# Attention's second scores computed by token: q as the stationary operand, other banks, two buffers of exponentials

### What does this kernel compute?

```python
batch, n_heads, seq, head_dim, n_pack = 8, 8, 576, 64, 32      # all float32
scale = 1.0 / np.sqrt(q.shape[-1])

def sm_attn(qq, kk, vv):
    s = scale * np.matmul(qq, kk.transpose(0, 1, 3, 2))
    s = s - np.max(s, axis=-1, keepdims=True)
    a = np.exp(s)
    a = a / (np.sum(a, axis=-1, keepdims=True) + 1e-09)
    return np.matmul(a, vv)
p_packed = sm_attn(p, k, v)                 # 32 packed rows for each head
out = sm_attn(q, p_packed, p_packed)        # every token against the 32 packed rows
...
x = moe(x)      # 4608 tokens, 512 -> 1536 -> 512, gated
x = moe2(x)     # 4608 tokens, 512 -> 2048 -> 512
```

### What does the change do?

The second scores are computed with a 128-token chunk of q as the stationary operand and the 32 packed rows moving. They come out with tokens on the partitions, so the copy to `lT` and `turn` are gone. The number of matmuls per batch in `s2` goes from 16 (288 moving columns each) to 40 (32 moving columns each); the records of the trace count every one of these float32 matmuls twice. The exponentials `a2` now have two buffers and the two head halves as outer axis. The last 64 tokens of both halves are stacked on 128 partitions, so the last unit is one 128x128 block instead of 64x256. The three difference steps of VectorE run one after another, `p1` comes before the scores of batch b+2, the packed rows' product `pk` before the first sum, and several PSUM banks change places.

```diff
-    l_ps = ps[:, 5:5 + NE, :]
+    l_ps, l_rest = ps[:, 0:NE, :], ps[:, 2, 0:P]
     ps = [ps[:, i, :] for i in range(8)]
-    L_BANKS = (0, 1, 2)
-    T2_BANKS = (0, 2, 2)
-    T1_BANKS = (7, 3, 4)
+    L_BANKS, L_REST_BANK = (0, 1), 2
+    T2_BANKS = (2, 6, 6)
+    T1_BANKS = (3, 5, 4)
     PK_BANK = 7
     X0_BANK = SS0_BANK = 1
-    M0_BANKS = ([ps[3], ps[4]], [ps[5], ps[6]])
+    M0_BANKS = ([ps[3], ps[4]], [ps[0], ps[1]])
...
+    def weights2(b, j):
+        if j == NU - 1:
+            return a2[b % 2][:, 0, NC - 1, :].rearrange("p (h k) -> p h k", k=NP)
+        return a2[b % 2][:, :, 2 * j:2 * j + 2, :].rearrange("p e c (g k) -> p e (c g) k", k=NP)
+    def heads2(t, j):
+        if j == NU - 1:
+            return t[:, 0, G * (NC - 1):G * NC]
+        return t[:, :, 2 * G * j:2 * G * j + 2 * G]
+    def spread2(t, j):
+        if j == NU - 1:
+            return heads2(t, j).unsqueeze(2).broadcast_to([P, G, NP])
+        return heads2(t, j).unsqueeze(3).broadcast_to([P, NE, 2 * G, NP])
...
-        def back_copy(b, half):
-            act.wait_ge(s2_done, 2 * b + half + 1)
-            nc.scalar.activation(lT[:, :, half * HALF:half * HALF + HALF], l_ps[:, :, 0:HALF],
-                                 ACT.Copy).then_inc(lT_done, 1)
         def back_exp(b, j):
-            cs, n = unit2(j)
             act.wait_ge(sub2_done, NU * b + j + 1)
-            e = a2[0:n, cs[0]:cs[-1] + 1, :]
+            e = weights2(b, j)
             nc.scalar.activation(e, e, ACT.Exp, scale=SCALE).then_inc(exp2_done, 1)
...
-            back_copy(b, 0)
             if b + 1 < B:
-                front_a1T(b + 1, 0)
-            back_copy(b, 1)
+                for i in range(3):
+                    front_a1T(b + 1, i)
             if b >= 1:
                 copy_aT(act, b - 1, 1, ps[T2_BANKS[1]])
             if b == B - 1:
                 scale.split_hi(act, 0, 0)
-            if b + 1 < B:
-                front_a1T(b + 1, 1)
-                front_a1T(b + 1, 2)
             if b >= 1:
                 copy_aT(act, b - 1, 2, ps[T2_BANKS[2]])
-            if b == B - 1:
-                chunk_hi(M0_AT[b])
             back_exp(b, 0)
             back_exp(b, 1)
+            if b in M0_AT:
+                chunk_hi(M0_AT[b])
+            back_exp(b, 2)
+            if b in X0_AT:
+                square(X0_AT[b][0])
+            if b + 1 < B:
+                front_pkT(b + 1)
             if b + 2 < B:
                 front_exp(b + 2)
-            if b in X0_AT:
-                square(X0_AT[b][0])
-            if b == B - 2:
-                chunk_hi(M0_AT[b])
             if b + 1 < B:
-                front_pkT(b + 1)
                 copy_aT(act, b, 0, ps[T2_BANKS[0]])
-            back_exp(b, 2)
             if b in X0_AT:
                 square(X0_AT[b][1])
...
-            cs, n = unit2(j)
-            k = len(cs) * H
-            dve.wait_ge(l_done, NU * b + j + 1)
-            x = ps[L_BANKS[j]][0:n, 0:k * NP].rearrange("p (h k) -> p h k", k=NP)
-            m = max2[0:n, cs[0]:cs[-1] + 1, :].rearrange("p c h -> p (c h)")
-            nc.vector.tensor_reduce(m, x, AX.X, ALU.max).then_inc(max2_done, 1)
+            dve.wait_ge(l_done, 2 * b + j // 2 + 1)
+            if j == NU - 1:
+                x = l_rest.rearrange("p (h k) -> p h k", k=NP)
+            else:
+                x = l_ps[:, :, 2 * P * j:2 * P * j + 2 * P].rearrange("p e (h k) -> p e h k", k=NP)
+            nc.vector.tensor_reduce(heads2(max2, j), x, AX.X, ALU.max).then_inc(max2_done, 1)
             dve.wait_ge(max2_done, NU * b + j + 1)
-            e = a2[0:n, cs[0]:cs[-1] + 1, :].rearrange("p c (h k) -> p (c h) k", k=NP)
-            nc.vector.tensor_tensor(e, x, m.unsqueeze(2).broadcast_to([n, k, NP]),
-                                    ALU.subtract).then_inc(sub2_done, 1)
+            nc.vector.tensor_tensor(weights2(b, j), x, spread2(max2, j), ALU.subtract).then_inc(sub2_done, 1)
...
-            back_sub(b, 0)
-            back_sub(b, 1)
-            if b == B - 1:
+            for j in range(NU):
+                back_sub(b, j)
+            if b + 1 < B:
+                front_pk(b + 1)
+            back_sum(b, 0)
+            if b in M0_AT:
                 chunk_lo(M0_AT[b])
-            back_sum(b, 0)
             if b + 2 < B:
                 front_max(b + 2)
             if b == SUM0_AT:
                 scale.mean(dve, 0, ps[SS0_BANK])
             if b == SCALE0_AT:
                 scale.inverse(dve, 0)
-            if b + 1 < B:
-                front_pk(b + 1)
-            back_sub(b, 2)
             back_sum(b, 1)
             back_sum(b, 2)
-            if b == B - 2:
-                chunk_lo(M0_AT[b])
...
-        def s2(b, half):
-            for g in range(G):
-                for e in range(NE):
-                    last = nc.tensor.matmul(ps[5 + e][NP * g:NP * g + NP, 0:HALF], pkT[D * e:D * e + D, g, :],
-                                            q_sb[b % 2][D * e:D * e + D, g, half * HALF:half * HALF + HALF],
-                                            start=True, stop=True)
-            last.then_inc(s2_done, 1)
-        def turn(b, j):
-            cs, n = unit2(j)
-            for i, c in enumerate(cs):
-                for e in range(NE):
-                    at = (i * NE + e) * P
-                    last = nc.tensor.transpose(ps[L_BANKS[j]][0:n, at:at + P], lT[:, e, c * P:c * P + n], ident[:, :])
-            last.then_inc(l_done, 1)
+        def s2(b):
+            for c in range(NC):
+                n, rest = chunk(c), c == NC - 1
+                if rest and b >= 1:
+                    pe.wait_ge(aT_done, NU * b - NU + 1)
+                for g in range(G):
+                    at = (0 if rest else c * P) + NP * g
+                    for e in range(NE):
+                        out = ps[L_REST_BANK][n * e:n * e + n] if rest else ps[L_BANKS[e]]
+                        last = nc.tensor.matmul(out[:, at:at + NP], q_sb[b % 2][D * e:D * e + D, g, c * P:c * P + n],
+                                                pkT[D * e:D * e + D, g, :], start=True, stop=True)
+                if c >= NC - 2:
+                    last.then_inc(l_done, 1)
...
-            pe.wait_ge(exp1_done, min(NE * b + 2 * NE, NE * B))
-            s2(b, 0)
+            if b >= 1:
+                pe.wait_ge(sub2_done, NU * b - 1)
+            if b - 1 in X0_AT:
+                pe.wait_ge(s.squared, X0_AT[b - 1][1] + 1)
+            if b == SCALE0_AT:
+                pe.wait_ge(s.mean_done, 1)
+            s2(b)
             if b + 1 < B:
                 t1(b + 1, 0)
-            pe.wait_ge(lT_done, 2 * b + 1)
-            if b >= 1:
-                pe.wait_ge(aT_done, NU * b - NU + 1)
-            turn(b, 0)
-            s2(b, 1)
+                t1(b + 1, 1)
+                t1_rest()
             if b >= 1:
                 transpose_a2(pe, b - 1, 1, ps[T2_BANKS[1]])
             if b + 1 < B:
-                t1(b + 1, 1)
-                t1_rest()
-            pe.wait_ge(lT_done, 2 * b + 2)
-            if b == SCALE0_AT:
-                pe.wait_ge(s.mean_done, 1)
-            turn(b, 1)
+                p1(b + 1)
             if b >= 1:
                 pe.wait_ge(aT_done, NU * b - NU + 2)
                 transpose_a2(pe, b - 1, 2, ps[T2_BANKS[2]])
             if b + 2 < B:
                 pe.wait_ge(a1T_done, 3 * b + 6)
+                if b >= 1:
+                    pe.wait_ge(aT_done, NU * b)
                 s1(b + 2)
             if b == SUM0_AT:
@@ -886,12 +883,11 @@
                 pe.wait_ge(s.pkg_in, 16)
                 if b + 1 < B:
                     pe.wait_ge(a1T_done, 3 * b + 6)
+                else:
+                    pe.wait_ge(sub2_done, NU * b + 2)
                 folded.up(pe, 0, M0_AT[b], M0_BANKS[M0_AT[b]])
-            if b >= 1:
-                pe.wait_ge(aT_done, NU * b)
-            turn(b, 2)
             if b + 1 < B:
-                p1(b + 1)
                 if b in X0_AT:
                     pe.wait_ge(s.a_in[0], 16)
                     pe.wait_ge(s.pk_in, 16)
@@ -899,9 +895,14 @@
                     pe.wait_ge(sub2_done, NU * b + 2)
                     x(X0_AT[b][0])
                 tp(b + 1)
+                pe.wait_ge(sub2_done, NU * b + NU)
                 transpose_a2(pe, b, 0, ps[T2_BANKS[0]])
                 if b in X0_AT:
                     x(X0_AT[b][1])
+            else:
+                pe.wait_ge(aT_done, NU * b)
```

More of the change, by code:

```diff
@@ L411, in two @@
         return [sem(f"{name}{i}") for i in range(2)]
-    (q0, k0, v0, a1, a1T, lT, p_sb, pk, pkT, pkg) = s.map.row(
+    (q0, k0, v0, a1, a1T, a2_even, p_sb, pk, pkT, pkg) = s.map.row(
         s.map.THIRD, ("q0", [P, G, S], F32), ("k0", [P, G, S], F32), ("v0", [P, NC, G * P], F32),
-        ("a1", [P, NE, S], F32), ("a1T", [P, NC, NE * P], F32), ("lT", [P, NE, S], F32),
+        ("a1", [P, NE, S], F32), ("a1T", [P, NC, NE * P], F32), ("a2_even", [P, NE, NC, P], F32),
```

(63 more changed lines are left out.)

### What did one profiled run look like?

One profiled execution on the slowest core, in us unless ns is written; L12 is line 12 of the kernel. 1 busy time (PEld: TensorE's weight loads), 2 busy tenths in 40 slices (PEclk: granted clock), 3 DMA queues, 4 the chain that ended last, 5 costly groups with the idle time before them and its releaser, 6 DMA issues.

```text
span 1568.4 us, 29186 instructions
## 1 busy us (share of the span) xinstructions
PE 1533.3 (98%) x10808; PEld 1355.7 (86%) x10808; DVE 756.0 (48%) x1418; ACT 645.7 (41%) x1362; POOL 613.1 (39%) x629
## 2 busy tenths in 40 slices
PE   6879999999999999999999999999999999999999
PEld 3548889898989899898998989898988898989998
DVE  4874544445454544445444535444534544544333
ACT  4665444444454544444433323333323333323232
POOL 1335434434343434434554424433433433432222
PEclk9999999999999999999999999999999999999999
DMA  9982212212121112112336456547446546544642
GB/s 377 399 313 71 97 54 78 73 63 84 37 95 43 72 53 83 66 63 103 130 137 261 167 232 222 199 173 277 176 194 253 197 175 261 192 191 181 230 183 106
DMA packets 63082, 249.24 MB, mean 159 GB/s; under 512 B 5392, under 2 KB 22800, under 8 KB 46864
## 3 DMA queue, kind: packets, MB, share of 16 engines
q1 hardware_dynamic: 62992, 248.01, 42.1%
HBM read 200.28 MB, written 47.71 MB: 158 GB/s over the span
## 4 chain that ended last, share of the span: by engine, by line
PE 93%; DVE 4%; ACT 2%; issue 0%; DMA 0%; POOL 0%; SPq 0%; ACTq 0%
PE ps L1548 25%; PE ps L1526 22%; PE ps L1163 20%; PE ps L1176 19%; PE ps L220 3%; PE ps L129 1%; DVE max L686 1%; PE ps L845 1%; PE ps L834 1%; PE ps L775 0%; PE ps L154 0%; DVE sum L724 0%; PE ps L801 0%; DVE a L716 0%; DVE max L713 0%
## 5 line engine op out<-in xcount | busy, mean ns | idle before, releaser
L1548 PE MATMUL ps<-w_down,h_part 128*128 128x512 f32 x1728 | 428.7, 393 | 0.0
L1365 POOL TENSOR_TENSOR h_part<-c,h_part 128x384 fp32r<-128x384 f32 x192 | 210.7, 1101 | 470.4 <-ACT h_part L1394 470.4
L1526 PE MATMUL ps<-x,w_up 128*128 128x384 f32 x2016 | 383.1, 336 | 0.3 <-DVE c L1447 0.2
L1548 PEld LDWEIGHTS ps<-w_down,h_part 128*128 128x128 f32 x1728 | 321.5, 188 | 58.3
L1526 PEld LDWEIGHTS ps<-x,w_up 128*128 128x128 f32 x2016 | 357.4, 188 | 16.6 <-issue 1.0
L1163 PEld LDWEIGHTS ps<-h_part,w_rest 128*128 128x128 f32 x2304 | 313.3, 188 | 52.5 <-issue 50.4
L1163 PE MATMUL ps<-h_part,w_rest 128*128 128x288 f32 x2304 | 345.6, 299 | 0.0
L1176 PE MATMUL ps<-a_part,m_part 128*128 128x288 f32 x2304 | 337.0, 295 | 8.0 <-DVE hid L1127 4.1
L1176 PEld LDWEIGHTS ps<-a_part,m_part 128*128 128x128 f32 x2304 | 313.7, 188 | 11.7 <-DVE hid L1127 5.4
L1046 POOL TENSOR_TENSOR h_part<-hid,h_part 128x288 fp32r<-128x288 f32 x192 | 159.9, 833 | 359.1 <-ACT h_part L1084 359.1
L1127 DVE TENSOR_TENSOR hid<-hid,ps 128x288 f32<-128x288 f32 x192 | 86.4, 450 | 275.4 <-ACT hid L1082 275.4
(11 more groups left out here) (93 smaller groups left out, 947.9 us busy)
## 6 DMA issues: line engine op xcount, KB each, us to landing
w_up<-w2d SPq DMA_DIRECT2D x48, 1792.0 KB, 7.3
w_down<-w2d SPq DMA_DIRECT2D x48, 1024.0 KB, 7.4
w2d<-ring SPq DMA_DIRECT2D x56, 256.0 KB, 2.0
k<-kT SPq DMA_DIRECT2D x8, 1152.0 KB, 11.1
q<-qT SPq DMA_DIRECT2D x8, 1152.0 KB, 11.6
yT<-y_out SPq DMA_DIRECT2D x16, 576.0 KB, 3.0
x_raw<-yT SPq DMA_DIRECT2D x6, 1536.0 KB, 10.4
v<-v SPq DMA_DIRECT2D x8, 1024.0 KB, 11.8
```

What stands on the lines that cost most here:

```text
L1365: nc.gpsimd.tensor_tensor(part[:, 1, :], c[:, k, :], part[:, 0, :].bitcast(F32), ALU.subtract).then_inc(h_lo, 1)
L1526: last = nc.tensor.matmul(bank(pair, j), W.tile(pair, j, w, k), xin.x[turn][:, j, x, k, :], start=(k == 0 and q == 0), stop=(k == 1 and q ...
L1548: last = nc.tensor.matmul(ps[:, t, :], h_part[:, pair % 2, k, h, at:at + P], W.down[:, pair % 2, f, w * BANK:w * BANK + BANK], start=(pair ...
```

### How long did it take before?

| | value |
|---|---|
| time, median of 3 runs | 1570.67 us (1567.9 to 1571.4) |
| the profiled execution's own time | 1570.26 us |
| its span in the trace | 1568.4 us |
| TensorE busy | 1533.3 us (98%) |
| VectorE, ScalarE, GpSimd busy | 756.0, 645.7, 613.1 us |
| chain that ended last, by engine | TensorE 93%, VectorE 4%, ScalarE 2% |
| DMA | 249.24 MB, mean 159 GB/s over the span |

### Faster or slower?

The kernel now needs 2.9% more time.

The changed kernel takes 1615.12 us (median of 4 runs, 1612.91 to 1618.02) against 1569.33 us (1567.9 to 1571.4): a ratio of 1.0291, 95% interval 1.0279 to 1.0303. It is slower by 46 us. The profiled execution took 1618.02 us with a span of 1616.1 us; the span is 47.7 us longer than before.

The account below looks back on a forecast made before the run. The attention step was taken as a loop over several nearly full engines (TensorE, VectorE, DMA). Growing from 9.8 to 10.7 us for about 8 steps, it adds 7 us, MLPs unchanged: 1577 us, range 1564 to 1592.

Parts of the forecast that it names:

- the 2.7 us that the prediction counted as removed: TensorE, each attention step: two groups of second scores (0.65 us) and the turnings (about 0.66 + 0.45 + 0.3 us) go.
- A load of 128 columns at 50 to 60 ns: TensorE, new second scores: 80 recorded loads take 4.0 to 4.8 us, 1.3 to 2.1 us more than they replace.
- The way to a faster kernel: Second scores: 64-row halves load side by side, 2.5 us; step about 9.2 us, time 1566 us; faster by over 0.2%: 0.33.
- A step of 10.7 us in place of 9.8: Regular attention step: lengthens from 9.8 to 10.7 us through added TensorE time and a later VectorE quotient and turning.
- About eight steps of that growth: Attention: the longer step counts for about 8 steps, +7 us in all, while the MLPs stay.
- The full DMA engines: Attention step: DMA engines full at 405 GB/s, so they, like TensorE and VectorE, leave not much room.

### Why was the prediction half right and mostly too small?

Slower was forecast, and the kernel is slower; but 7 us were forecast (1577 us, 1564 to 1592) and 46 us were measured (1615.12 us, ratio 1.0291). The direction rests on a reason that held: at full clock the new loads take 4.43 us a batch, more than the 2.7 us that the prediction counted as removed. The size failed on the clock first and on the waits second.

The main cause of the measured outcome is that making the scores with q stationary replaces 3.7 us of TensorE a batch by a string of 80 recorded loads, 9216 stationary columns a batch, that stands on the path at its full length, and in which TensorE's granted clock falls to 0.50 for most of the time. The blocks took 6.0 to 8.0 us, 57.6 us in all against 29.3 us for the old scores and turnings, and the eight turnings behind each block took 1.90 us in place of 0.9. Three runs show it. With every scores matmul issued twice the kernel took 1675.02 us in its single execution, 60 us more, so each further 9216 columns cost 7.5 us: the blocks are on the path. With the same loads and matmuls that move 128 columns in most places in place of 32 the clock stayed at 1.00 in most of the attention, the blocks at 4.4 to 5.4 us in the middle, and the kernel took 1591.66 us: half of the 46 us is the clock. All four executions agree: mean clocks of 0.993 to 0.997 over the whole run, against 0.971 to 0.979 for the changed kernel. With the scores by token in the order of the kernel before it took 1620.3 us, so the new order of work isn't the cause.

Point by point:

- A load of 128 columns at 50 to 60 ns, and so the new scores at 4.0 to 4.8 us a batch: right at full clock, where 32 loads of 128 columns took 1.91 us, 60 ns each, and all 80 took 4.43 us (16 of the 80 have 64 columns, which the prediction counted as 128). It was read off a stretch at full clock and applied to a stretch that would not keep it. This is the step that failed: at half clock the same 80 loads took 8.0 us, and the eight blocks together 57.6 us where eight at full clock would take 35.4. The prediction had the clock column in view (1.00 in the window it quoted) and did not ask whether the changed work would hold it. The trace before could have raised the doubt only in part: it showed clocks of 0.50 to 0.73 near 22, 62 and 100 us, behind waits, but no row in which the clock fell in the midst of gapless work.
- The way to a faster kernel, that the loads of the two head halves in the two row halves of the array run beside each other and the scores take 2.5 us: it did not happen. 9216 columns at 2.4 GHz are 3.84 us, and 4.43 us was the shortest block in any run. The rule of the Trainium skill, page TensorEngine Tiling (Array Packing), section Key Properties, that different tiles can execute loads and matmuls in parallel, would have given about half of it if loads also ran beside loads. The trace agrees for matmuls under loads (57.9 us for both with 56.4 us of loads) and gives no gain from load beside load.
- A step of 10.7 us in place of 9.8: too small even at full clock, where regular steps took 12.5 us (scores matmuls of 32 to 128 columns, from 50.56 to 63.03 us) and the one such step in the old order of work 12.1 us. The prediction added the extra TensorE time to the step and took about half of it back for the copies that go. It left out that the copies of the first attention's turned weights (a1T), the product with v, the second copy to aT, the exponential, the sum, the quotient and the turning now follow the block one by one: 8.0 us behind a block of 4.43. VectorE stood idle for 32.3 us in eight waits for the scores. Setting the first two exponentials free of one copy gave 3.6 us in the changed kernel and 1.2 us, within the spread, with the wide matmuls, so the exponential's place does not explain the 12.5.
- About eight steps of that growth: seven full steps from the first block to the last grew from 11.0 to 17.1 us, 43 us; the remaining 5 us of the span lie in the last block and behind it.
- The full DMA engines, named as a limit of the step, did not bind: they moved 258 GB/s from 20 to 140 us after the change, against about 400 before.

So of the 46 us about 23 are the clock, by the run with the wide matmuls. From the clock columns TensorE spent about 92 us at half clock in the changed kernel and about 14 us in the kernel before; with the wide matmuls it was about 10 us, and some 5 us of the first block (an estimate from its 6.99 us), so that run has nearly the clock of the kernel before. The 22 us that it still lies above that kernel (1570.11 us, measured beside it) are the loads and the string of waits behind them at full clock. Roughly: 7 us were forecast, a regular step at full clock is 1.8 us longer than forecast, 14 us in eight, and the clock takes 23; that is 44 of the 46 us. How the part at full clock divides between the loads and the string of waits was not settled; that a step in the old order took 12.1 us against 12.5 speaks for the loads, but it is one step. Three of the eight blocks with wide matmuls still ran partly at the lower clock, so the split is approximate.

Why the clock falls was not shown beyond this comparison: TensorE was busy without a gap in the slow blocks, and with the same loads and more columns moved between them more blocks ran at full clock (none of eight with 32 columns, four with 32 to 128, five and nearly a sixth with mostly 128). Other ways to hold the clock were not tried. The Trainium skill, page TensorE: Matmul & The Clock Gate, section on the HAM clock gate, says that the gate goes by how busy TensorE has recently been. The busy columns of the profile did not tell the clock here: with TensorE at 100% and its weight path at 98% of the block (5.87 of 6.00 us, 7.57 of 7.70) it read 0.68 and 0.52.

### What carries over to other kernels?

Price a swap of the stationary and the moving operand by the stationary columns that it loads, not by the multiplications. Here, in recorded instructions, 80 loads with 9216 columns a batch took the place of 32 loads of 32 columns and 32 matmuls of 288, and cost more than these and the turnings that they saved: 7.2 us against 3.7. Before a step is shortened into many loads with few moving columns, price the loads at both clock levels, and read the granted clock of exactly those stretches afterwards, since busy time looks the same at either. Where the engines wait for a block, as here, expect to pay its full length, whatever the busy shares of the loop before said. And where the clock column reads 1.00 over work that took longer than the same work elsewhere, trust the duration: the clock records at the start of a trace can be missing.

### What did the runs show of the hardware?

- TensorE can be busy without a gap and run at half clock: busy for all of 7.70 us at a clock of 0.52 in the changed kernel, and 0.50 for 40 us at a busy share of 95% (19.04 of 20 us, twice) with the scores by token in the old order.
- Moving more columns through the same loads made the program faster: 1606.81 us with 32 to 128 columns in each matmul, 1591.66 us with mostly 128, against 1615.12 us with 32. At full clock the block was 4.43 us in both, and 4.41 us in three pieces with 32 columns (1.91, 1.91 and 0.59 us), so the added columns cost nothing in it and the gain is the clock.
- A load of 128 columns in a string took 60 ns at full clock and 111 ns at half (1.91 and 3.56 us for 32), though the loads went to the two row halves of the array in turn. The Trainium skill, page TensorE: Matmul & The Clock Gate, section LDWEIGHTS, gives the columns divided by 1.2 in ns, by our estimate 107 ns for 128; the trace agrees with that at half clock and has a little over half of it at full.
